# Global queries of two head pairs in one 128-row unit, and local values in two transfers a pair

## The edit

Two consecutive pairs (a duo) now share one global unit of 128 rows, so that a duo takes five rounds: two local units, the global unit, two local units. There are four score buffers for the local units instead of two. The windows of the local values are laid out so that one transfer with 256-byte pieces fills all windows at even positions of both heads, and one all those at odd positions. A pair's value loads are then 8 transfers instead of 12. At the borders of a head the windows hold rows of the neighbouring head, under probabilities that the mask makes zero. The value load of an even pair waits for the global unit of the duo before; that of an odd pair for the last unit of the duo before.

```diff
+    DUOS = PAIRS // 2
+    STEPS = 5
+    LAST = STEPS * DUOS
+    B_STEPS = STEPS * H // 4
...
-    VW, at = place(at, "v_windows", [P, 2, JT, 2, D], F32)
+    VW, at = place(at, "v_windows", [P, 2, 2, 2, QT, D], F32)
...
-    SM0, at = place(at, "scores0", [P, QT, KEYS], F32)
-    SM1, at = place(at, "scores1", [P, QT, KEYS], F32)
-    SMG, at = place(at, "scores_global", [2 * SG, GK], F32)
+    SM4, at = place(at, "scores", [P, 4, QT, KEYS], F32)
+    SMG, at = place(at, "scores_global", [P, GK], F32)
     PT1, at = place(at, "probsT1", [P, 2, SL], F32)
+    PTG, at = place(at, "probsT_global", [P, SL], F32)
     PG, at = place(at, "probsT_global_keys", [P, 2, P], F32)
+    PGG, at = place(at, "probsT_global_global", [SG, P], F32)
...
+        SM_OF, PX_OF = {0: 0, 1: 1, 3: 2, 4: 3}, {0: 0, 1: 1, 3: 0, 4: 1}
+        GLOBAL = 2
+
+        def earlier(j, r, k):
+            return (j, r - k) if r >= k else (j - 1, r - k + STEPS)
+
 
...
-            def load_v(i, z, first=False):
+            v_rows = v_n.rearrange("h s d -> (h s) d")
+
+            def load_v(j, z, first=False, last=False):
+                i = 2 * j + z
                 two = bass.ds(2 * i, 2)
                 if not first:
-                    sp.wait_ge(s_O, 3 * (i - 1))
+                    sp.wait_ge(s_O, STEPS * j if z else STEPS * j - 2)
                 sp.dma_start(vrow[:, z, :, :, :].rearrange("p h j d -> p h (j d)"), v_p[:, two, :]).then_inc(s_v[z], 16)
-                for h in range(2):
-                    v = v_n[bass.ds(2 * i + h, 1), :, :].rearrange("o s d -> (o s) d")
-                    sp.dma_start(VW[:, z, 2:JT:2, h, :],
-                                 v[P - WINDOW:SL - WINDOW, :].rearrange("(m p) d -> p m d", p=P)).then_inc(s_v[z], 16)
-                    sp.dma_start(VW[:, z, 1:JT - 1:2, h, :],
-                                 v[WINDOW:SL - P + WINDOW, :].rearrange("(m p) d -> p m d", p=P)).then_inc(s_v[z], 16)
-                ends = v_n[two, :, :].rearrange("h s d -> s h d")
-                sp.dma_start(VW[WINDOW:P, z, 0, :, :], ends[0:P - WINDOW]).then_inc(s_v[z], 16)
-                sp.dma_start(VW[0:P - WINDOW, z, JT - 1, :, :], ends[SL - P + WINDOW:SL]).then_inc(s_v[z], 16)
+                for u in range(2):
+                    windows = VW[:, z, u, :, :, :].rearrange("p h m d -> p (h m) d")
+                    start = 2 * SL * i + (2 * u - 1) * WINDOW
+                    if first and z == 0 and u == 0:
+                        sp.dma_start(windows[WINDOW:P, 0, :], v_rows[0:P - WINDOW, :]).then_inc(s_ve, 16)
+                        sp.dma_start(windows[:, 1:, :], v_rows[P - WINDOW:2 * SL - WINDOW, :].rearrange(
+                            "(m p) d -> p m d", p=P)).then_inc(s_v[z], 16)
+                    elif last and u == 1:
+                        sp.dma_start(windows[0:P - WINDOW, 2 * QT - 1, :],
+                                     v_rows[2 * SL * (i + 1) - P + WINDOW:2 * SL * (i + 1), :]).then_inc(s_ve, 16)
+                        sp.dma_start(windows[:, 0:2 * QT - 1, :], v_rows[start:start + 2 * SL - P, :].rearrange(
+                            "(m p) d -> p m d", p=P)).then_inc(s_v[z], 16)
+                    else:
+                        sp.dma_start(windows, v_rows[bass.ds(start, 2 * SL), :].rearrange(
+                            "(m p) d -> p m d", p=P)).then_inc(s_v[z], 16)
                 sp.dma_start(vgr[:, z, :, :], vg_p[:, two, :]).then_inc(s_v[z], 16)
                 for n in range(QT):
                     sp.dma_start(VG[n * SG:(n + 1) * SG, z, n, :],
...
+            def attn_exp(j, r):
+                act.wait_ge(s_nb, STEPS * j + (r + 1))
+                if r == GLOBAL:
+                    a = act.activation(SMG[:, :], SMG[:, :], ACT.Exp, bias=nb[:, 0, r, 0:1],
+                                       scale=SCALE, accum_out=rs[:, 0, r, 0:1])
+                else:
+                    sm, z, c = SM[SM_OF[r]], r // 3, r % 3
                     for t in range(QT):
-                        a = act.activation(SM[c][:, t, :], SM[c][:, t, :], ACT.Exp, bias=nb[:, z, c, t:t + 1],
+                        a = act.activation(sm[:, t, :], sm[:, t, :], ACT.Exp, bias=nb[:, z, c, t:t + 1],
                                            scale=SCALE, accum_out=rs[:, z, c, t:t + 1])
-                else:
-                    a = act.activation(SMG[:, :], SMG[:, :], ACT.Exp, bias=nb[0:2 * SG, z, c, 0:1],
-                                       scale=SCALE, accum_out=rs[0:2 * SG, z, c, 0:1])
                 a.then_inc(s_exp, 1)
 
...
+            def attn_P1(j, r):
+                act.wait_ge(s_P1, STEPS * j + (r + 1))
+                dst = PTG[:, :] if r == GLOBAL else PT1[:, PX_OF[r], :]
+                act.activation(dst, bank(PT1_B), copy).then_inc(s_P1c, 1)
...
                 else:
-                    a = dve.tensor_tensor_reduce(out=SMG[:, :], in0=ps[0:2 * SG, 0:GK], in1=zeros[0:2 * SG, :],
+                    a = dve.tensor_tensor_reduce(out=SMG[:, :], in0=ps[:, 0:GK], in1=zeros[:, :],
                                                  scale=1.0, scalar=-3.0e38, op0=ALU.add, op1=ALU.max,
-                                                 accum_out=mx[0:2 * SG, z, c, 0:1])
...
+            def attn_P2(j, r):
+                dve.wait_ge(s_P2, STEPS * j + (r + 1))
+                if r == GLOBAL:
+                    a = dve.tensor_copy(PGG[:, :], bank(PT2_B, P)[0:SG, :])
+                else:
+                    a = dve.tensor_copy(PG[:, PX_OF[r], :], bank(PT2_B, P))
+                a.then_inc(s_P2c, 1)
+
...
+            def duo(j, first=False):
+                for r in range(STEPS):
+                    attn_max(j, r)
+                    if not (first and r < 2):
+                        attn_P2(*earlier(j, r, 2))
+                    if not (first and r < 3):
+                        attn_out(*earlier(j, r, 3))
+                    if r == 2 or r == 4:
+                        z = r // 2 - 1
+                        split_lo(bass.ds((2 * j + z) * PC, PC), z, 2 * j + (z + 1))
 
...
+            def attn_S(j, r):
+                n = STEPS * j + r
+                if r % 3 == 0:
+                    pe.wait_ge(s_Tc, 6 * j + (r + 3))
+                if r == GLOBAL:
+                    pe.wait_ge(s_Tc, 6 * j + 6)
                 if not (isinstance(n, int) and n == 0):
                     pe.wait_ge(s_max, n)
-                if c < 2:
-                    pe.sem_inc(s_Sgo, 1)
-                    for j in range(4 * c, 4 * c + 4):
-                        u, at = j % 2, j % 4 // 2 * KEYS
+                pe.sem_inc(s_Sgo, 1)
+                if r != GLOBAL:
+                    z, c = r // 3, r % 3
+                    for q in range(4 * c, 4 * c + 4):
+                        u, at = q % 2, q % 4 // 2 * KEYS
                         for h in range(2):
-                            r = slice(h * D, (h + 1) * D)
+                            d = slice(h * D, (h + 1) * D)
                             m = pe.matmul(ps[u * QU:(u + 1) * QU, h * BANK + at:h * BANK + at + KEYS],
-                                          qT[r, z, j * QU:(j + 1) * QU], kT[r, z, j, :], start=True, stop=True)
+                                          qT[d, z, q * QU:(q + 1) * QU], kT[d, z, q, :], start=True, stop=True)
                 else:
-                    pe.matmul(ps[0:2 * SG, 0:SL], qgT[:, z, :], kT[:, z, :, SG + WINDOW:SG + WINDOW + QU],
-                              start=True, stop=True)
-                    m = pe.matmul(ps[0:2 * SG, SL:GK], qgT[:, z, :], kT[:, z, 0, 0:SG], start=True, stop=True)
+                    for z in range(2):
+                        pe.matmul(ps[z * 2 * SG:(z + 1) * 2 * SG, 0:SL], qgT[:, z, :],
+                                  kT[:, z, :, SG + WINDOW:SG + WINDOW + QU], start=True, stop=True)
+                    for z in range(2):
+                        m = pe.matmul(ps[z * 2 * SG:(z + 1) * 2 * SG, SL:GK], qgT[:, z, :], kT[:, z, 0, 0:SG],
+                                      start=True, stop=True)
                 m.then_inc(s_S, 1)
 
...
+            def attn_P(j, r):
+
+                n = STEPS * j + r
                 pe.wait_ge(s_exp, n + 1)
                 if not (isinstance(n, int) and n == 0):
                     pe.wait_ge(s_P1c, n)
-
...
+                if r != GLOBAL:
+                    sm = SM[SM_OF[r]]
                     for t in range(QT):
-                        m = pe.transpose(bank(PT1_B)[:, t * P:(t + 1) * P], SM[c][:, t, SG:KEYS], ident[:, :])
-                    m.then_inc(s_P1, 1)
-                    if not (isinstance(n, int) and n == 0):
-                        pe.wait_ge(s_P2c, 2 * i + c)
-                    pe.wait_ge(s_px, 2 * i + c + 1)
-                    pe.transpose(bank(PT2_B, P), PX[:, c, :, :].rearrange("p t g -> p (t g)"), ident[:, :]
-                                 ).then_inc(s_P2, 1)
+                        m = pe.transpose(bank(PT1_B)[:, t * P:(t + 1) * P], sm[:, t, SG:KEYS], ident[:, :])
                 else:
```

(206 more changed lines are left out.)

71 lines of the change are left out of this document (25 added, 46 removed).

## What the kernel has to compute

```python
# B, H, Sl, D, Sg, window = 4, 8, 512, 64, 32, 32
k_all, v_all = concat([k_g, k_l], 2), concat([v_g, v_l], 2)
out_g = softmax(scale * q_g @ k_all.T) @ v_all          # 32 global queries a head see every key
s_ll = where(abs(i - j) <= window, scale * q_l @ k_l.T, -1e9)
out_l = softmax(concat([scale * q_l @ k_g.T, s_ll])) @ v_all
x = concat([out_g, out_l], 2)                           # rows (b, s), columns (h, d)
x = top1_moe(x, w_gate, w_output_gate, w1, w2)          # 8 experts, 512 -> 1024 -> 512, ReLU
return elu(x @ w_in) @ w_out                            # 2304 x 512 -> 2048 -> 512
```

## Baseline

| what | value |
|---|---|
| time, median of 3 (lowest to highest) | 904.97 us (903.19 to 905.35) |
| profiled execution: its own time, its span | 901.44 us, 899.5 us |
| mean granted TensorE clock | 0.973 |
| busy over the whole span: PE, DVE, ACT | 93%, 49%, 47% |
| chain that ended last, whole span: PE, SyncE's queue (SPq) | 73%, 15% |

### Its profile

How to read it: one execution, slowest core, us unless ns; L and a number is a source line. 1 busy time by engine, 2 the same in 40 slices (tenths; PEclk the granted TensorE clock), 3 DMA queues, 4 the chain that set the end, 5 groups by cost and what they waited for, 6 DMA issues and landing times.

```text
span 899.5 us, 17494 instructions
## 1 busy us (share of the span) xinstructions
PE 834.4 (93%) x4966; PEld 670.5 (75%) x4967; DVE 441.2 (49%) x1176; ACT 418.7 (47%) x990; POOL 75.5 (8%) x150
## 2 busy tenths in 40 slices
PE   4998998994699999999898999999999999999995
PEld 3766666641588888888686888888889988888994
DVE  2566666646734455466624665343434434343441
ACT  4777887744114444355514554333333433334332
POOL 5000000000111111111111000100010010001001
PEclk9999999997699999999998999999999999999998
DMA  7566665593112546466715421000110100011000
GB/s 197 141 152 159 155 150 145 129 351 107 36 36 67 201 140 223 138 198 209 269 47 175 153 71 47 36 0 13 36 47 1 48 35 0 12 35 47 0 23 35
DMA packets 111485, 91.39 MB, mean 102 GB/s; under 512 B 78112, under 2 KB 82208, under 8 KB 111456
## 3 DMA queue, kind: packets, MB, share of 16 engines
q1 hardware_dynamic: 106416, 74.51, 28.4%
q0 software_dynamic: 5040, 16.52, 5.1%
HBM read 75.79 MB, written 15.20 MB: 101 GB/s over the span
## 4 chain that ended last, share of the span: by engine, by line
PE 73%; SPq 15%; issue 4%; DVE 3%; ACT 2%; DMA 2%; ACTq 1%; POOL 0%; DVEq 0%
PE ps L1383 21%; PE ps L1393 21%; PE ps L1316 12%; PE ps L1337 10%; SPq L327 4%; SPq L349 3%; PE ps L1238 2%; PE ps L1326 2%; SPq L340 1%; SPq L342 1%; PE ps L1362 1%; PE ps L1226 1%; PE ps L1298 1%; ACT weights_hi L614 1%; SPq L330 1%
## 5 line engine op out<-in xcount | busy, mean ns | idle before, releaser
L753 ACT ACTIVATE h_relu<-ps 128x384 f32<-128x384 f32 (+1 forms) x80 | 42.7, 534 | 164.2 <-DVE h_min L1087 164.2
L1383 PE MATMUL ps<-x2T_hi,weights_hi 128*128 128x384 f32 (+1 forms) x320 | 114.7, 358 | 1.8 <-DVE x2T_lo L1067 1.8
L1383 PE MATMUL ps<-x2T_lo,weights_hi 128*128 128x384 f32 (+1 forms) x320 | 114.3, 357 | 0.0
L1383 PE MATMUL ps<-x2T_hi,weights_lo 128*128 128x384 f32 (+1 forms) x320 | 114.3, 357 | 0.0
L1393 PE MATMUL ps<-weights_hi,elu_hi 128*128 128x512 f32 x272 | 108.5, 399 | 0.0
L1393 PE MATMUL ps<-weights_hi,elu_lo 128*128 128x512 f32 x272 | 107.2, 394 | 0.0
L1393 PE MATMUL ps<-weights_lo,elu_hi 128*128 128x512 f32 x272 | 107.0, 393 | 0.0
L1091 DVE SCALAR_TENSOR_TENSOR h_relu<-h_min,h_relu 128x384 f32<-128x384 f32 (+1 forms) x80 | 49.0, 612 | 91.1 <-ACT h_min L754 91.1
L1087 DVE TENSOR_SCALAR h_min<-ps 128x384 f32<-128x384 f32 (+1 forms) x80 | 48.7, 608 | 75.8 <-PE ps L1383 75.7
L1094 DVE TENSOR_TENSOR elu_lo<-h_relu,elu_hi 128x384 fp32r<-128x384 f32 (+1 forms) x80 | 48.9, 612 | 50.7 <-ACT elu_hi L756 50.7
L838 DVE TENSOR_TENSOR weights_lo<-stage_a,weights_hi 128x512 f32 (+1 forms) x80 | 51.4, 688 | 39.7 <-ACT weights_hi L614 39.7
(11 more groups left out here) (228 smaller groups left out, 1498.2 us busy)
## 6 DMA issues: line engine op xcount, KB each, us to landing
stage_a<-in_moe_w SPq DMA_DIRECT2D x64, 256.0 KB, 3.1
stage_b<-in_moe_w SPq DMA_DIRECT2D x48, 256.0 KB, 4.6
v_windows<-in_v_l SPq DMA_DIRECT2D x64, 96.0 KB, 2.5
y_sorted<-y_row POOLq DMA_DIRECT2D x20, 256.0 KB, 2.3
q_rows<-in_q_l SPq DMA_DIRECT2D x32, 128.0 KB, 2.7
k_rows<-in_k_l SPq DMA_DIRECT2D x32, 128.0 KB, 2.7
v_rows<-in_v_l SPq DMA_DIRECT2D x16, 256.0 KB, 2.8
x_rows<-x_tiles SPq DMA_DIRECT2D x4, 1024.0 KB, 8.5
```

Source lines behind the costliest of these rows:

```text
L753: act.activation(rl[:, f % 2, 0:w], bank(U_B[f % 2], w), ACT.Relu).then_inc(s_rl, 1)
L1383: a = pe.matmul(bank(U_B[f % 2], w), wt[:, k * F2 + f * P:k * F2 + (f + 1) * P], x[:, k, 0:w], start=(k == 0 and x is x2h[z] and wt is wh) ...
```

## Forecast, written ahead of the run

The prediction took SyncE issuing transfers to bound attention, with TensorE the next limit. A pair falls from 10.3 to 8.6 us, 1.7 us over about 15 pairs is 25 us, so 905 - 25 = 880 us, range 869 to 893 us.

## On the chip

Run time went down by 1.5%.

The changed kernel takes 890.44 us (median of four, 887.2 to 892.77) against 904.11 us for the kernel before on the same chip: a ratio of 0.9845, 95% interval 0.9816 to 0.9874, so 1.5% faster. The forecast was 880 us. The profiled execution took 887.2 us, with a span of 885.6 us.

What follows compares the result with a forecast made beforehand.

Steps and rivals of the forecast that it cites:

- Main cause of the gain: Attention stage: SyncE issuing transfers is the bound, 10.26 us a pair without a pause; the change removes four transfers a pair.
- What four transfers less are worth to SyncE: SyncE's queue in attention: four window issues and what lies between take 2.18 us, leaving about 8.1 us a pair.
- Some back pressure: DMA engines in attention: bigger window transfers raise busy share from 64% to about 77%, some back pressure but no new limit.
- What the engines need without SyncE: Attention: a pair takes about 8.6 us, set by TensorE and its round trips, not by SyncE.
- the start value: TensorE in attention: computing alone could do a pair in about 9.3 us, from its instruction rate at 25 to 40 us.
- The saving: Shared global unit in attention: halved transposes and possibly overlapping global matmul groups take 0.5 to 0.8 us off a pair.
- A wait that was named, but as the unlikely side: Late value loads stall each duo about 5 us; a pair takes some 11 us, total about 915 us; slower had chance 0.05.
- The sum: Attention: 10.3 - 8.6 = 1.7 us gained a pair, 25 us over about 15 pairs, 905 - 25 = 880 us.

## Review

### Why the forecast had the right direction and too large a gain

**Main cause of the gain: right.** Attention was bound by SyncE issuing 19 transfers a pair one after another, and the change takes away four. With only the transfers changed and the six rounds of two pairs kept, the kernel took 891.97 us; with both changes 890.44 us; the kernel before took 904 us. With the five rounds kept and the window loads cut up so that there were twelve value transfers again it took 910.23 us, in part at a lower granted clock. So the transfers made the gain, and the shared global unit has no measurable share in it. In the kernel before, SyncE's queue ran through the attention stage with hardly a pause. The Trainium skill, in Perfetto Trace Analysis, section What "DMA-bound" means, names this case: the issuing engine's sequencer track is solid, and that window is descriptor generation, not movement of data. The traces agree: the DMA engines were only 64% busy, and with fewer issues they reached 72 to 81%.

**What four transfers less are worth to SyncE: over-sized.** The prediction took off their 2.18 us a pair and came to about 8.1 us. The value block of a pair, from its first transfer to the weight piece behind it, went from 6.30 to 4.89 and 5.26 us, since the transfer issued behind the two 256 KB ones now takes 0.94 us instead of 0.32 us. A pass without a wait takes 8.67 to 9.25 us. Some back pressure was expected, but nothing was put into the sum for it.

**What the engines need without SyncE: the step that failed.** The prediction read 9.3 us a pair from the instruction rate between 25 and 40 us, where SyncE did not yet hold the engines up, took off 0.5 to 0.8 us for the shared global unit, and got 8.6 us, set by TensorE. With SyncE out of the way, six rounds for two pairs take 9.81 us a pair and five rounds take 9.33 us. So the start value was 0.5 us too low. The pace was in the trace: from 31.28 to 41.10 us, so 9.82 us, the kernel before went from one global unit to the next. But 15 us hold about one and a half pairs, whose rounds have unlike numbers of instructions, so 11.5 instructions a us is not the rate of a whole pair (109 in 9.82 us, 11.1 a us). The saving was 0.49 us, at the lower edge. Nor is the limit TensorE's work alone. In the kernel with six rounds, no piece of the chain of waits from 60 to 130 us is TensorE's; ScalarE has about 70% of it and VectorE 13%. With five rounds and SyncE relieved, ScalarE has about half and TensorE a quarter, and TensorE is busy 16.04 of 18.65 us (86%). That the 0.49 us come from ScalarE's and VectorE's part of the round that was dropped, and not from TensorE's halved transposes, follows from these chains and was not tested by itself. The Trainium skill, in Perfetto Trace Analysis, section Identifying the Most-Contended Engine, says that the busy time of matmuls is no good measure of how near TensorE is to its roofline. The traces agree: 96% busy in that early stretch was read as a limit, and in the kernel with the six rounds TensorE was busy 95.7% (19.14 us of 20) without being on the chain of waits at all.

**A wait that was named, but as the unlikely side.** The prediction said that value loads released in the middle and at the end of a duo could stall each duo by 5 us, and gave slower 0.05. A wait for the release exists and is small: 8.0 us in seven duos on SyncE's queue. It also works otherwise than was said, since what comes late is not the values but the weight piece. The even pair's value loads wait for the global output of the duo before, and because the weight piece is issued behind them, the splits of the piece and the next rounds wait too. That loop takes 19.1 us where it sets the pace, against 18.65 us when the piece is issued first. At the start of attention one duo took 22.0 us instead of 18.8 us with the piece first, but at a granted clock of 0.92 instead of 1.00, so how much of this is the loop stays open. With the piece issued first the kernel took 882.29 us. Whether six rounds for two pairs would also gain from that order was not run.

**The sum.** Forecast were 1.7 us a pair over 15 pairs, 25 us, and so 880 us; measured were 890.44 us. The steady pace went from 10.54 to 9.50 us a pair, which is 1.04 us. Of the 0.66 us a pair that are missing, 0.73 us are the engines' need (9.33 instead of 8.6 us) and 0.17 us the loop (9.50 instead of 9.33 us), less 0.24 us because the kernel before took 10.54 and not 10.3 us a pair (the pass that was read took 10.26 us, the next one 11.13 us). Over 15 pairs that is 10 us. But 15 pairs at 1.04 us would still be a gain of 15.6 us, and the steady pace does not hold at the ends: between the first and the last use of the values attention went from 158.0 to 147.4 us, only 10.6 us. In the kernel before the last pair took only 8.3 us, and in the changed kernel one early duo took 22.0 us. Another 1.7 us were gained at the beginning and 1.6 us behind attention, neither of them in the forecast, and make it the 13.9 us between the traces. So the 10 us of the pace come near the 10.4 us by which the forecast was too low partly by luck: 5.0 us were lost at the ends and 3.3 us gained outside.

### What to carry to other kernels

When one queue issues everything, read its timeline like that of an engine: the pass of a loop through it is a limit, and an order within it ties together things that have nothing to do with each other, as here a weight piece and the release of a value buffer. Merging transfers saves their issue time less what the bigger ones hold up behind them, so measure the whole block and not the single issue. And an engine's pace "without the bottleneck" is not to be taken from an instruction rate over a stretch that is no whole number of loop passes, or from TensorE's busy share. It can be read between two like instructions where the bottleneck does not yet act, and it shows when the bottleneck is taken away, as two different kernels did here with the same 18.65 us.

### What the runs showed of the hardware

- The time of an issue on SyncE's queue depends on what was issued ahead of it. The 16 KB transfer of the global value rows took 0.32 us (median) behind transfers of at most 96 KB, 0.33 us with the same bytes in six transfers, and 0.94 us behind two of 256 KB made of 256-byte pieces. Each of the two large ones took 0.43 us (median) itself, against 0.34 to 0.43 us for each of the six smaller ones.
- Five small transfers a pair were as well served by GpSimd: 0.54 us for the first and 2.08 us for the other four, with no loss of pace (18.65 us a duo). The Trainium skill, in DMA: Bandwidth & Descriptors, section Issuing engines are not separate DMA queues, says that starting transfers from several engines saves only the sequencer's time to start them. The trace agrees: SyncE waited 30.5 us up to 150 us for releases by the global output where it had waited 8.0 us, and the DMA share from 80 to 118.6 us was 0.81 against 0.79 with the piece first, where SyncE issues them all.
- Two groups of matmuls that each use 64 columns of weights and write to different halves of the output rows overlap. The global outputs of two pairs (16 matmuls with weights of 128x64) took 1.09 us in the changed kernel, as did the 8 matmuls of one pair in the kernel with six rounds.
- Less work did not mean a higher granted clock. In the kernel with five rounds and twelve value transfers a pair, TensorE was busy for 138.42 of the first 180 us at a mean granted clock of 0.89, and in the kernel before for 154.42 us at 0.98. Why is left open.
